# Attention and two MLPs: the keep mask by two sign passes on ScalarE in slots 1 to 9, with first-layer weight splits and preparations re-timed

## The diff under test

In slots 1 to 9 ScalarE computes sign(32nd - s), which is -1, 0 or 1, and then sign(1 - that), which is 1 where the score is kept and 0 elsewhere; both write over the score tile. They stand first in ScalarE's slot. POOL leaves out its comparison for these nine slots' masks. The first layer's sixteen weight blocks are split in slots up to 9 instead of up to 16, and blocks 12 and 14 go from VectorE to POOL. The fifth to twelfth preparations move from slots 11, 13, 17, 19, 29, 31, 33, 35 to 7, 9, 12, 15, 17, 28, 30, 32. The slots in which blocks are stored do not move.

```diff
--- before.py
+++ after.py
@@ -29,18 +29,19 @@
 SLOTS = 72
 NORMAL = 64
 RANK_OPS = 2 * TOPK // 8 - 1
+SIGNED = 9
 PREPS = BATCH * PAIRS
 PREP_ORDER = (1, 2, 3, 0, 4, 5, 6, 7, 8, 9, 10, 11, 12, 13, 14, 15)
-PREP_SLOT = (-1, 1, 3, 5, 11, 13, 17, 19, 29, 31, 33, 35, 38, 41, 44, 47)
+PREP_SLOT = (-1, 1, 3, 5, 7, 9, 12, 15, 17, 28, 30, 32, 38, 41, 44, 47)
 WBLOCKS = 16
 W_ORDER = [("in", 0)] + [x for j in range(7) for x in (("in", j + 1), ("out", j))] + [("out", 7)]
-W1_SLOT = [-1, 0, 0, 2, 4, 6, 7, 8, 9, 10, 12, 14, 14, 15, 15, 16]
+W1_SLOT = [-1, 0, 0, 1, 2, 2, 3, 4, 4, 5, 6, 6, 7, 8, 8, 9]
 W2_PER_SLOT = (1, 2, 2, 1, 2, 2, 1, 2, 2, 1)
 W_SLOT = W1_SLOT + \
          [19 + s for s, c in enumerate(W2_PER_SLOT) for _ in range(c)]
 
 
-STAGE_SLOT = [-1, -1, -1, 0, 1, 2] + [s - 1 for s in W_SLOT[6:]]
+STAGE_SLOT = [-1, -1, -1, 0, 1, 1] + [s - 1 for s in W_SLOT[6:]]
 STORE_SLOT = [max(W_SLOT[i] + 1, 3 + i) if i < WBLOCKS else W_SLOT[i] + 1
               for i in range(2 * WBLOCKS)]
 JOBS = [(1, 0), (1, 1), (2, 0), (2, 1), (1, 2), (1, 3), (1, 4), (1, 5), (2, 2), (2, 3), (2, 4), (2, 5),
@@ -125,7 +126,7 @@
 
 def by_vector(i):
 
-    return i in (12, 14) or (i >= WBLOCKS and i % 2 == 1)
+    return i >= WBLOCKS and i % 2 == 1
 
 
 def stage_at(i):
@@ -243,6 +244,7 @@
         negated = sem("negated")
         exp_done = sem("exp_done")
         keep_done = sem("keep_done")
+        below = sem("below")
         masked = sem("masked")
         main_turned = [sem(f"main_turned{i}") for i in range(2)]
         shared_turned = sem("shared_turned")
@@ -725,6 +727,17 @@
                                               bias=bias[rows, t:t + 1], scale=SCALE)
                     last.then_inc(exp_done, 1)
 
+            def keep_by_sign(n, t):
+
+                u = 2 * n + t
+                s = s_sb[u % 4]
+                act.wait_ge(exp_done, u + 1)
+                act.wait_ge(rank_step, 2 * RANK_OPS * (n + 1) - 1 + t)
+                act.activation(s[:, :], s[:, :], ACT.Sign, bias=top[n % 2][:, t, TOPK - 1:TOPK],
+                               scale=-1.0).then_inc(below, 1)
+                act.wait_ge(below, u + 1)
+                act.activation(s[:, :], s[:, :], ACT.Sign, bias=1.0, scale=-1.0).then_inc(keep_done, 1)
+
             def copy_main(n, t):
                 act.wait_ge(main_turned[t], n + 1)
                 if n:
@@ -831,6 +844,9 @@
             def slot(n):
                 here, nxt, before = n < SLOTS, n + 1 < SLOTS, 0 <= n - 1 < SLOTS
                 q = 3 * n
+                if 0 < n <= SIGNED:
+                    for t in range(2):
+                        keep_by_sign(n - 1, t)
                 x_at(n)
                 hi_at(q - 1)
                 curve_at(q)
@@ -1065,8 +1081,9 @@
                 s, pr = s_sb[u % 4], prob[n % 2]
                 pool.wait_ge(exp_done, u + 1)
                 pool.wait_ge(rank_step, 2 * RANK_OPS * (n + 1) - 1 + t)
-                pool.tensor_scalar(s[:, :], s[:, :], top[n % 2][:, t, TOPK - 1:TOPK], None,
-                                   ALU.is_ge).then_inc(keep_done, 1)
+                if n >= SIGNED:
+                    pool.tensor_scalar(s[:, :], s[:, :], top[n % 2][:, t, TOPK - 1:TOPK], None,
+                                       ALU.is_ge).then_inc(keep_done, 1)
                 pool.wait_ge(keep_done, u + 1)
                 if not packed(n):
                     cols = slice(SEQ * t, SEQ * (t + 1))
```

## What the kernel has to compute

```python
scores = scale * q @ k.T                          # 4 batches x 8 heads, 576 x 576, head_dim 64
kth = np.partition(scores, -32)[..., -32:-31]     # 32nd largest of each row
scores = np.where(scores >= kth, scores, -1e9)
attn = exp(scores - max); attn /= attn.sum(-1) + 1e-9
x = (attn @ v), heads merged                      # 2304 x 512
h = x @ w_in                                      # 512 -> 2048
g = where(h >= 1, h, where(h <= -1, 0, (h + 1)**2 / 4)); x = g @ w_out
h = maximum(x @ moe2_w_in, 0); out = h * h @ moe2_w_out
```

## Where the time went without the edit

| what | value |
|---|---|
| median of the runs | 1289.71 us |
| profiled execution | 1291.56 us, span 1289.8 us |
| PE busy | 1197.6 us (93%) |
| DVE busy | 850.2 us (66%) |
| ACT busy | 777.6 us (60%) |
| POOL busy | 776.7 us (60%) |
| POOL comparison, 128 x 576 | 144 times, mean 1766 ns |
| POOL mask multiplication | 128 times, mean 1428 ns |

### Profiler output for the unedited kernel

The page is one execution under the profiler, slowest core; times in us unless marked ns, Lnnn a source line. Parts: engine busy times, 40 slices in busy tenths (PEclk is TensorE's granted clock), DMA queues, the critical chain, the costliest instruction groups (busy, mean ns, idle before and its releaser), DMA issues.

```text
span 1289.8 us, 24436 instructions
## 1 busy us (share of the span) xinstructions
PE 1197.6 (93%) x8760; PEld 1135.1 (88%) x8760; DVE 850.2 (66%) x1896; ACT 777.6 (60%) x1761; POOL 776.7 (60%) x636
## 2 busy tenths in 40 slices
PE   3878878898999999999999999999999999999998
PEld 2767877888888889999999999999999999999997
DVE  7998989889897679989889997878850111110000
ACT  5545665777575567676766675656654565654443
POOL 5977878776886766777766667566662222222222
PEclk9866999999999999999999999999999999999999
DMA  6786573685778973452336852355529500780000
GB/s 240 268 300 240 215 253 128 235 292 208 282 273 331 354 279 116 138 176 92 120 123 238 323 203 65 114 153 183 182 70 350 227 34 1 254 334 6 29 17 17
DMA packets 96263, 240.64 MB, mean 187 GB/s; under 512 B 7824, under 2 KB 47760, under 8 KB 83856
## 3 DMA queue, kind: packets, MB, share of 16 engines
q1 hardware_dynamic: 96144, 239.09, 51.8%
HBM read 167.23 MB, written 71.83 MB: 185 GB/s over the span
## 4 chain that ended last, share of the span: by engine, by line
PE 65%; ACT 8%; DVE 8%; POOL 7%; DMA 5%; issue 5%; SPq 1%; ACTq 0%; POOLq 0%
PE h_ps L598 19%; PE y_ps L619 14%; PE y_ps L613 11%; PE score_ps L598 6%; PE pv_ps L557 5%; DVE top L887 4%; PE tr_ps L530 3%; DVE rest L889 3%; PE score_ps L495 2%; POOL prob L1073 2%; POOL s_sb L1068 2%; POOL kq_lo L1052 2%; DMA stage<-in_w_dram 1%; ACT prob L716 1%; DMA kq_scratch<-kq_hi 1%
## 5 line engine op out<-in xcount | busy, mean ns | idle before, releaser
L1086 POOL TENSOR_TENSOR g_lo<-g_sb,g_hi 128x256 fp32r<-128x256 f32 x288 | 217.6, 756 | 435.3 <-ACT g_hi L800 233.7
L598 PE MATMUL h_ps<-xt_hi,w_in 128*128 128x256 f32 x1880 | 391.3, 291 | 13.0 <-ACT r_sb L782 7.1
L598 PEld LDWEIGHTS h_ps<-xt_hi,w_in 128*128 128x128 f32 x1880 | 309.6, 191 | 17.4 <-ACT r_sb L782 8.6
L887 DVE MAX8 top<-rest 128x8 f32<-128x576 f32 x432 | 304.7, 746 | 0.4
L1068 POOL TENSOR_SCALAR s_sb<-s_sb,top 128x576 f32<-128x576 f32 x144 | 254.3, 1766 | 35.4 <-DVE top L887 35.2
L598 PE MATMUL h_ps<-xt_lo,w_in 128*128 128x256 f32 x940 | 266.3, 283 | 0.0
L613 PE MATMUL y_ps<-g_hi,w_out 128*128 128x256 f32 x1152 | 232.9, 285 | 0.4 <-POOL g_lo L1086 0.3
L889 DVE MATCH_REPLACE8 rest<-top,rest 128x576 f32<-128x576 f32 x288 | 211.5, 741 | 0.0
L619 PE MATMUL y_ps<-w_out,g_hi 128*128 128x512 f32 x576 | 203.9, 395 | 0.9 <-ACT ys L766 0.9
L613 PEld LDWEIGHTS y_ps<-g_hi,w_out 128*128 128x128 f32 x1152 | 190.5, 193 | 1.9 <-POOL g_lo L1086 0.5
L1073 POOL TENSOR_TENSOR prob<-s_sb,prob 128x576 f32<-128x576 f32 x128 | 182.8, 1428 | 10.7
(11 more groups left out here) (86 smaller groups left out, 2000.8 us busy)
## 6 DMA issues: line engine op xcount, KB each, us to landing
w_in<-w_scratch SPq DMA_DIRECT2D x32, 1024.0 KB, 6.8
w_out<-w_scratch SPq DMA_DIRECT2D x32, 1024.0 KB, 8.1
ks<-kq_scratch SPq DMA_DIRECT2D x47, 576.0 KB, 5.1
qs<-kq_scratch SPq DMA_DIRECT2D x156, 128.0 KB, 4.2
w_scratch<-w_in SPq DMA_DIRECT2D x16, 1024.0 KB, 7.4
w_scratch<-w_out SPq DMA_DIRECT2D x16, 1024.0 KB, 7.3
v_sb<-in_vv_dram SPq DMA_DIRECT2D x48, 325.0 KB, 4.4
stage<-in_w_dram SPq DMA_DIRECT2D x24, 512.0 KB, 6.0
```

What stands on the lines that cost most here:

```text
L598: last = pe.matmul(h_bank(k), wi[:, f // 2, w, m, cols], x[:, m, :], start=(m == 0 and n == 0), stop=(m == KT - 1 and n == 2))
L887: dve.max(best, src[:, :]).then_inc(rank_step, 1)
L1086: pool.tensor_tensor(g_lo[k % 2][:, :], g_sb[k % 2][:, :], g_hi[k % 2][:, :].bitcast(F32), ALU.subtract).then_inc(g_lo_done, 1)
```

## Timing with the edit

New time over old: 0.9843, so faster.

The changed kernel takes 1268.46 us (median of 4 runs, 1268.27 to 1270.31) against 1289.47 us before: ratio 0.9843, 95% interval 0.9826 to 0.986, or 21 us less. (One of the four runs of the kernel before took 2301.94 us, the other three 1288.24 to 1289.71; the ratio is formed without it and is not the quotient of the medians.) The forecast was 1284.5 us with a range down to 1275.

The account below looks back on a forecast made before the run. VectorE's ranking was taken to pace slots up to about 120 us, and TensorE to be nearly full from slot 18; +3 us early and -8 us later gave -5 us, 1284.5 us, between 1275 and 1293 us.

Parts of the forecast that it names:

- The step that failed: From slot 18 on: order of work is the old one and TensorE nearly full, so the difference is kept.
- That taking comparisons off POOL shortens nothing by itself: Up to about 120 us: VectorE paces the slots, so taking 18 comparisons (32 us) off POOL shortens nothing by itself.
- That it makes room for the weight splits: Slots 1 to 9: POOL without comparisons has room for about 1.5 weight splits (1.05 us) a slot.
- The cost of slots 1 to 9, +3 us: Slots 1 to 9: sign passes, added splits and preparations, and transfers pulled into a busy DMA stretch charged 3 us.
- The strongest way to the slower side: Slots 2 to 9: crowded staging transfers make in-order ScalarE wait 1.5 us in each of eight; 12 instead of 3, 1294 us.
- The return in slots 13 to 17, -5 us: Four slots between 165.40 and 219.55 us fall from 13.5 towards about 12.3 us without weight splits: 5 us gained.
- -3.2 for -1: Slots 10 to 12: part of the return in slots 10 to 17, 1 us gained.
- This last term: Slots 17 to 19: 2 us gained, since slot 19 loses its preparation.

## Looking back

### Why the prediction was wrong

The change brought 21 us (1289.47 to 1268.46 us) where 5 were forecast. The main cause of the difference is the late preparations of keys and queries: moving them off the odd slots 29 to 35 is worth 9 to 10 us alone, and the forecast gave them nothing. In the profiled executions, 23.0 us apart, 18 us more than forecast were gained: 11.0 of them in slots 31 to 38, 3.5 in slots 17 to 21, 2.2 in slots 10 to 13 and 1.2 in slots 13 to 17.

**The step that failed** was the sentence that from slot 18 on the order of work is the old one and TensorE nearly full, so that the difference is only kept. The order was not the old one: four preparations move there. And TensorE was not full: the kernel before needed 100.9 us from slot 31 to 38, with slots of 18.58 and 17.18 us, the kernel after 89.9. In the kernel before, SyncE's in-order queue stored a preparation in an even slot and then held the key load of the same slot for 5.8 us until the store had landed; the load for the next preparation stood behind that and behind two 1 MB reloads, was issued only 4.7 and 5.6 us ahead of its slot (slots 33 and 35), and took 10.3 and 11.2 us. ScalarE waited 2.59, 2.92 and 3.26 us for it in the middle of slots 31, 33 and 35, with everything behind it in its list, and TensorE waited for ScalarE. From slot 31 to 38 TensorE was idle for 7.5 us, and its same products took 3.6 us longer, at a mean granted clock of 0.97 where the kernel after has 1.00.

With only these four preparations moved to slots 28, 30, 32 and 34 the kernel before took 1280.18 us instead of 1289.95 (ratio 0.9917, 0.9886 to 0.9949). With them put back in the kernel after, it took 1277.64 us instead of 1268.46. Moved to 30, 32 and 34, so as late as the key loads allow, the gain stayed (1268.9 us): it is the order in the queue, and the crowd of slots 33 to 35 costs some 2 us. Whether the even slot or the one slot of distance between store and key load does it, no run separates. The forecast read a busy share of 92.5% from 400 to 500 us as full; in the kernel after it is 99.4%, so the missing 7% were mostly these stops.

**That taking comparisons off POOL shortens nothing by itself.** Right for the whole kernel within the noise: with the sign passes alone, ratio 0.9985 (0.9966 to 1.0003). In slots 0 to 10 it is open. With the sign passes alone they took 100.7 us, against 103.9 and 106.8 us in two runs without them, but with the new preparations and the old weight slots 104.7 us with and 105.3 without. The forecast had read VectorE's 17.99 to 20.00 of 20 us as its being the only limit; the missing 2 us of 20 between 100 and 120 us lie in slot 9, of 13.95 us, where something else held it.

**That it makes room for the weight splits.** Right, and this is what the sign passes are for. With the weight splits moved alone, POOL is busy 19.67 us of 20 between 80 and 100 us and slots 0 to 10 take 7.7 us more; slots 13 to 17 gain 7.5, and the kernel stands at 1289.54 us against 1289.95. With the comparisons given back to POOL in the changed kernel it takes 1275.73 us, 7.3 more.

**The cost of slots 1 to 9, +3 us.** The number is within the scatter: +3.6 in the profiled executions, +6.5 against the other execution with the old work in these slots. The forecast charged it to sign passes, splits and staging transfers together. The passes themselves take 0.77 and 0.68 us, four of them 2.9 us where 3.3 were estimated, and cost nothing measurable alone. The early weight blocks do: with the passes in place, slots 0 to 10 take 110.4 us with them and 104.7 without. The strongest way to the slower side, staging transfers that stop ScalarE in each of eight slots, did not come: one such wait, for the fourth block in slot 1, is on the chain.

**The return in slots 13 to 17, -5 us.** Right: -6.2, four slots of 12.0 us where 12.3 were forecast. In slots 10 to 13 it was -3.2 for -1, and in slots 17 to 21 it was -5.5 for -2. This last term was mis-sized: without its preparation slot 19 takes 12.68 us instead of 14.05 and slot 20 takes 14.47 instead of 17.67. In slot 19 of the kernel before POOL did the preparation's subtraction (2.79 us) and a weight block's (2.60 us) one behind the other, and its masks came late: between 250 and 270 us TensorE waited 4.7 us for them, and in the kernel after, from 230 to 258 us, not at all. The preparations alone bring 4.9 us there.

**Parts that don't add.** By the ratios, the sign passes alone bring 2 us, the early weights alone 1 and the preparations alone 6, each give or take 2 to 3, together 9; all three bring 20. Taken out of the changed kernel they cost 7, 12 and 13 us. Two pairs carry the difference. The sign passes bring 2 us where the weight blocks stand in their old slots and 6 to 7 where they are early, as these fill POOL (the timed difference is near the noise; slots 0 to 10 gain 6.5 and 7.4 us by the passes in the second case). The preparations bring 6 us beside the old weight slots and 12 to 13 beside the early ones: moved to slots 12 and 15 they cost 6.4 us in slots 13 to 17 beside the old weight blocks, and 1.2 once these are gone. With sign passes and preparations no such gain is seen. The forecast added terms by stretch; that was no error, but one has to have every stretch in which something moves.

What stays open: slots 0 to 10 vary by 2 to 3 us between runs with the same work there (103.9, 105.3 and 106.8 us with the old or nearly the old work), so the terms of that stretch are known no better than that. What makes them vary was not tried, nor was a split of the 3.2 us of slots 10 to 13.

### What to carry to other kernels

List every constant that a diff changes with the slots in which it acts, and look at each of these stretches, also where the average engine is "94% busy": two slots of 17.2 and 18.6 us among slots of 11.9 to 14.8 us stand out at once in a list of slot starts. A load that is needed soon must not stand in an in-order queue behind a load that waits for a store; the cure may be a shift by one slot and cost nothing. And where work is moved from one engine to another, ask whether the free time is then filled: relieving POOL was worth about 2 us alone (ratio 0.9985), filling it 1 (0.999), both together 7 (0.9944, 0.9921 to 0.9967).

### What the runs showed of the hardware

ScalarE's sign on 128 x 576 f32 took 774 ns in the mean with a bias from a tensor and 683 ns with a constant one; its exponential, with a bias from a tensor, took 775 ns. Between exponentials, copies and signs no table was loaded: the trace has one load in all, the same as before the change. The line is from the groups of ScalarE in the kernel after:

```profile
L670 ACT ACT_TABLE_LOAD x1 | 1.3, 1283 | 0.7 <-PEq L1190 0.7
```

The Trainium skill, ScalarE activation tables: per-element evaluation and per-set limits, section What a function is on this engine, gives 1283 ns for such a load between functions of different sets and says that two functions in one set need no switch. The one load of the trace has this duration, and by that rule exponential, copy, relu, square and sign stand in one set here.

A load of 608 KB took 10.3 to 11.2 us where two 1 MB reloads stood ahead of it in the queue (three such loads in slots 30 to 34 of the kernel before, one in the kernel after), and 4.9 us in the kernel after where none did (the load issued at 378.32 us). The figure is not fixed: with the four late preparations moved alone, two loads behind two reloads took 9.4 and 7.8 us. In the kernel after the load behind two reloads was no quicker than before (10.8 us); it was issued 9.5 us ahead of its slot in place of 4.7 to 5.6, and that was enough to take the wait away.

TensorE's granted clock fell behind two of its three stops: over the 4 us from 444 and from 476 us of the kernel before it was 0.59 and 0.64, part of the time at 1.2 GHz, and 1.00 for 4 us at a time from 404 to 444 us. Before the first fall TensorE had stood still for 2.3 us, before the second for 2.7; behind the stop of 2.0 us in slot 31 it did not fall.
